# Making the second copy of q's two parts with one DMA per head

**Profiler page.** How to read it: one execution, slowest core, us unless ns; L and a number is a source line. 1 busy time by engine, 2 the same in 40 slices (tenths; PEclk the granted TensorE clock), 3 DMA queues, 4 the chain that set the end, 5 groups by cost and what they waited for, 6 DMA issues and landing times.

```text
span 737.8 us, 9494 instructions
## 1 busy us (share of the span) xinstructions
PE 718.2 (97%) x3566; PEld 634.6 (86%) x3566; DVE 491.1 (67%) x740; ACT 418.4 (57%) x547; POOL 87.9 (12%) x70
## 2 busy tenths in 40 slices
PE   8999799998999999999999999999999999999996
PEld 7655589997999899999999899999999999999995
DVE  3788799998654877798756578687956475553000
ACT  5988567787676646667665655666855551110000
POOL 3333332432323000000000000000000000000000
PEclk9999999999999999999999999999999999999999
DMA  5255368678667676556464466566545435666542
GB/s 126 62 145 133 110 199 269 230 254 252 224 208 248 189 216 189 189 175 209 161 193 148 146 182 203 154 200 194 193 147 175 157 126 209 216 226 238 221 171 76
DMA packets 118238, 135.90 MB, mean 184 GB/s; under 512 B 69328, under 2 KB 94352, under 8 KB 112048
## 3 DMA queue, kind: packets, MB, share of 16 engines
q1 hardware_dynamic: 117232, 131.16, 55.3%
q0 software_dynamic: 960, 4.13, 2.0%
HBM read 104.60 MB, written 30.67 MB: 183 GB/s over the span
## 4 chain that ended last, share of the span: by engine, by line
PE 91%; DMA 3%; ACT 2%; DVE 1%; SPq 1%; issue 1%; POOL 0%; ACTq 0%
PE acc_ps L362 21%; PE acc_ps L363 21%; PE acc_ps L364 21%; PE s_ps L322 4%; PE s_ps L323 4%; PE o_ps L337 4%; PE o_ps L352 4%; PE o_ps L353 4%; PE o_ps L354 4%; DMA qk_nat<-in_k 3%; PE qk_ps L307 2%; PE yt_ps L419 1%; SPq L211 1%; PE o_ps L445 1%; PE acc_ps L322 1%
## 5 line engine op out<-in xcount | busy, mean ns | idle before, releaser
L362 PE MATMUL acc_ps<-x_hi,w_pair 128*128 128x448 f32 x384 | 141.9, 370 | 2.9 <-DVE g_lo L687 2.2
L362 PE MATMUL acc_ps<-g_hi,w_pair 128*128 128x448 f32 x384 | 141.5, 369 | 0.0
L363 PE MATMUL acc_ps<-x_lo,w_pair 128*128 128x448 f32 x384 | 141.1, 368 | 0.0
L364 PE MATMUL acc_ps<-x_hi,w_pair 128*128 128x448 f32 x384 | 141.0, 367 | 0.0
L363 PE MATMUL acc_ps<-g_lo,w_pair 128*128 128x448 f32 x384 | 141.0, 367 | 0.0
L364 PE MATMUL acc_ps<-g_hi,w_pair 128*128 128x448 f32 x384 | 140.8, 367 | 0.0
L623 DVE TENSOR_TENSOR prob_lo<-prob,prob_hi 112x896 fp32r<-112x896 f32 x72 | 81.6, 1134 | 60.7 <-ACT prob_hi L516 60.7
L543 ACT ACTIVATE e_sb<-acc_ps 128x448 f32<-128x448 f32 x64 | 34.9, 545 | 115.4 <-PE acc_ps L364 115.4
L516 ACT CAST prob_hi<-prob 112x896 fp32r<-112x896 f32 x72 | 67.9, 943 | 50.4 <-PE o_ps L354 49.1
L508 ACT ACTIVATE prob<-prob,cap_sb 112x896 f32<-112x896 f32 x84 | 87.8, 1045 | 2.7
L505 ACT ACTIVATE prob<-s_ps,tanh_scale 112x896 f32<-112x896 f32 x78 | 78.6, 1008 | 12.1 <-PE s_ps L323 11.3
(11 more groups left out here) (69 smaller groups left out, 994.2 us busy)
## 6 DMA issues: line engine op xcount, KB each, us to landing
w_pair<-w_split SPq DMA_DIRECT2D x48, 768.0 KB, 4.8
w_pair<-w_split SPq DMA_DIRECT2D x36, 1024.0 KB, 5.0
w_split<-w_pair SPq DMA_DIRECT2D x16, 768.0 KB, 5.3
w_split<-w_pair SPq DMA_DIRECT2D x12, 1024.0 KB, 6.6
w_raw<-in_moe_w_in SPq DMA_DIRECT2D x16, 384.0 KB, 4.0
w_raw<-in_moe_w_out SPq DMA_DIRECT2D x12, 512.0 KB, 4.6
qk_nat<-in_q SPq DMA_DIRECT2D x48, 112.0 KB, 5.0
qk_nat<-in_k SPq DMA_DIRECT2D x48, 112.0 KB, 4.9
```

The lines of the kernel that those rows point to most:

```text
L362: nc.tensor.matmul(acc[:, 0:S], wh, rows_hi(a), start=first and a == 0, stop=False)
L363: nc.tensor.matmul(acc[:, 0:S], wh, rows_lo(a), start=False, stop=False)
L364: last = nc.tensor.matmul(acc[:, 0:S], wl, rows_hi(a), start=False, stop=final and a == blocks[-1])
```

**Timings so far.**

- median of 3 runs: 737.82 us (737.81 to 738.93)
- profiled execution: 739.68 us, its span 737.8 us
- granted TensorE clock, mean of the span: 0.994
- TensorE busy: 718.2 us, 97%
- VectorE busy: 491.1 us, 67%
- ScalarE busy: 418.4 us, 57%
- L605, q's low part (VectorE), 84 in the overlapped rounds and before: 51.8 us, 617 ns each
- L493, second copy of q's high part (ScalarE), 36: 18.9 us, 525 ns each
- SyncE's DMA queue, share of 16 DMA engines: 55.3%

**Reference program.**

```python
scores = cap * np.tanh(np.matmul(q, k.transpose(0, 1, 3, 2)) * scale / cap)
attn = np.exp(scores - scores.max(-1, keepdims=True))
attn = attn / (attn.sum(-1, keepdims=True) + 1e-09)
x = np.matmul(attn, v)                 # heads laid side by side: (1792, 768)
h = x @ w_in                           # 768 -> 2048
g = np.where(h > 0.0, h, np.exp(np.minimum(h, 0.0)) - 1.0)
out = g @ w_out                        # 2048 -> 768
```

**Patch.** From the third overlapped head on (except in rounds whose next head was already handled at the start), ScalarE no longer writes q's high part to partitions 64 to 127 and VectorE no longer computes the low part there. The two parts lie in one buffer, and SyncE issues one DMA from partitions 0 to 63 to 64 to 127 (two rows of 1,792 bytes each on 64 partitions, 224 KB) once the low part is ready. It stands in SyncE's program behind the transfers of the round's first gap and ahead of those of the second. TensorE waits for it before the scores of the head.

```diff
-        q_his = [sb(f"q_his{i}", [P, S], F32R) for i in range(2)]
-        q_los = [sb(f"q_los{i}", [P, S], F32R) for i in range(2)]
+        q_both = [sb(f"q_both{i}", [P, 2, S], F32R) for i in range(2)]
+        q_his = [q_both[i][:, 0, :] for i in range(2)]
+        q_los = [q_both[i][:, 1, :] for i in range(2)]
...
+            def copy_q(n):
+
+                i = n % 2
+                sp.wait_ge(qk_lo_ready, n + 1)
+                sp.dma_start(q_both[i][D:P, :, :].bitcast(F32),
+                             q_both[i][0:D, :, :].bitcast(F32)).then_inc(q_copied[i], 16)
...
-                    for gap in gaps_of(b)[s]:
+                    for part, gap in enumerate(gaps_of(b)[s]):
+                        if part == 1 and H < n < TOTAL - 1:
+                            copy_q(n + 1)
                         for item in gap:
                             weights(b - 1, item)
...
                     pe.wait_ge(qk_lo_ready, n + 1)
                     if n < H:
                         pe.wait_ge(q_doubled, n + 1)
+                    elif n > H + 1:
+                        pe.wait_ge(q_copied[i], 16 * ((n - H) // 2))
...
-                if n >= H:
+                if H <= n <= H + 1:
                     last = nc.scalar.copy(q_his[i][D:P, :], t_ps[0:D, 0:S])
...
-                for rows in (slice(0, D), slice(D, P)):
+                for rows in (slice(0, D), slice(D, P)) if n <= H + 1 else (slice(0, D),):
```

More of the change, by code:

```diff
@@ L136, in attention_feed_forward @@
         q_doubled = sem("q_doubled")
+        q_copied = [sem(f"q_copied{i}") for i in range(2)]
         scores_ready = sem("scores_ready")
```

**Effect.** New time over old: 1.0042, so close to no change.

The kernel with the change takes 741.88 us (median of 6 runs, 741.27 to 742.76) against 738.57 us in the same comparison; the ratio is 1.0042, with a 95% interval of 1.0031 to 1.0053. By the ratio it is slower by about 3.1 us. The profiled execution has a span of 740.6 us.

The account below looks back on a forecast made before the run. The prediction took TensorE, busy 97% of the span, to bound the kernel where the change acts. It summed 737.8 + 3 (short rounds) + 1 (y rounds) to about 741.5 us, with a range of 737.6 to 747.

Parts of the forecast that it names:

- Round 5 of each batch: Short round: low part ready about 345.2, copy lands 348.4 to 349.6, scores began 347.91; TensorE waits 0.5 to 1.7 us.
- 3.2 to 4.4 us that loads and stores of like size had suggested: Copy's landing time after issue, taken from transfers of 224 KB (3.2 us) and 112 KB (4.4 us).
- In the first batch's rounds with chunks of the output `y`: Copy issued behind a 1 MB weight store lands around 203, wanted about 0.4 us after 202.35; perhaps 1 us in all.
- the 6.3 us counted: In the y rounds, the copy issued at about 196.7 us may land around 203.
- Neither lies on the path that sets the end, so I count no gain for them.: Removing ScalarE's copy (about 0.53 us per head) and VectorE's subtraction (about 0.62 us) wins no time.
- the forecast's terms of 3, 1 and 0 us: Waits in three short rounds 5, 3 us; waits in five y rounds, 1 us; gain from relieving ScalarE and VectorE, none.

Follow-up runs that it names:

- relief alone: The change without the copy DMA and TensorE's wait for it, ScalarE and VectorE still relieved; 737.51 us, ratio 0.9983 to the kernel before.
- wait alone: Kernel before, engines making both copies, plus the change's DMA into a spare buffer and TensorE's wait for its landing; 743.75 us, ratio 1.0062.

**Why the prediction was right, and where its reasons were wrong.**

**Outcome.** The forecast was 741.5 us in a range of 737.6 to 747, slower at 0.65; 741.88 us was measured. The total and the mechanism were right: a DMA stands between the low part and the scores of the next head, and TensorE waits for it. The main cause of the measured outcome is that wait. With ScalarE and VectorE working as before, and the DMA and the wait for its landing added, the kernel took 743.75 us, a ratio of 1.0062; with the relief of the engines, no DMA and the second copy left out it took 737.51 us, 0.9983; the change as a whole is at 1.0042. Nearly all of the waiting is in the first batch of overlapped rounds: with the DMA in the other two alone the kernel took 738.53 us, for 738.97 us of the kernel before in that comparison. That the total came out within 0.4 us is in part luck, as the terms below show. The kernel before also took 738.57 us in this comparison and not the 737.8 us that the forecast starts from, and the forecast's own sum, 737.8 + 3 + 1, gives 741.8 and not 741.5.

**Round 5 of each batch (one hidden chunk in its gaps) is short: 0.5 to 1.7 us three times, say 3 us.** This term was too large for the second and third batch, and of the wrong place as a whole. In those two batches the copy landed in 2.9 us, less than the 3.2 to 4.4 us that loads and stores of like size had suggested, and TensorE lost about 0.3 us each time. With the DMA in the second and third batch alone the ratio is 0.9991 (0.9975 to 1.0007), so that these two waits are no more than what the relief wins. Only the short round of the first batch costs much. There the copy took 5.3 us beside loads of q, k and v, and its wait of 0.79 us comes on top of a wait of 3.15 us for the loads, while the granted clock is low; the delay against the kernel before grew by 1.6 us in the round that starts with these waits, round 6. About half of it is the wait, and about half, 0.8 us, the longer stretch at the low clock, for which the forecast had no term. The three short rounds cost 2.1 us in all, clock included, for 3 forecast.

**In the first batch's rounds with chunks of the output `y`, where the copy is issued behind a store of weights, 0 to 1 us in each of five, perhaps 1 us in all.** The place was right and the size somewhat small. The waits were 0.19 and 0.56 us in the profiled execution, besides smaller ones, and the delay grew by 1.4 us from round 7 to round 11. Issuing the copy ahead of the weights' store in the first batch alone brought the ratio from 1.0042 to 1.0016, about 1.9 us, though that also moved the copies of its earlier rounds. The landing was longer than the 6.3 us counted: 7.2 and 7.5 us for the two copies that TensorE waited for longest there.

**"Neither lies on the path that sets the end, so I count no gain for them."** This step failed. It says of the copy taken from ScalarE and the subtraction taken from VectorE that they win no time. The row of 0.8 us of waits for ScalarE at the scores was read as too small to matter, but it was on the path: the relief alone won 1.3 us (ratio 0.9983, 0.9967 to 0.9998), and in the trace two waits of 0.4 us are gone, and the two rounds that held them, the last of the first two batches, are 0.7 us shorter each. Taken together, the forecast's terms of 3, 1 and 0 us came to 2.1, 1.4 and -1.3 in the profiled executions. What it has no term for, a stretched VectorE step (1.4 us) and a longer wait for the loads (0.3 us), made up most of the rest there.

**What was not foreseen.** That the landing depends on what else is in flight. In the first batch the median was 6.1 us, in the later ones 3.0. Issued by ScalarE on a queue of its own the copies still took 5.3 us in the first batch, and 5.7 us in the later ones, where they now met a fetch of weights. That kernel took 739.8 us (1.0014), about the time of the one with the copies ahead of the store (739.95 us). In both the copies of the crowded rounds were issued earlier in the round and landed sooner than with the change, and no wait was left there; no run parts the two effects.

**What stays open.** What makes the clock stay low for longer at the start of round 6. Leaving this one head of 34 to the engines gave 740.88 us (1.0014, 0.9998 to 1.0030), about 2 us won by the ratio, but its profiled execution had the same low clock, with a longer wait for the loads of q and k (3.71 us) and none for a copy. No run issued the DMA without TensorE's wait, so what its traffic costs by slowing the loads of q and k is not known: that wait at round 6 was 2.40 to 2.81 us in the three kernels without copies in the first batch, and 2.88 to 3.71 us in the five with them. The first batch's delay in the profiled execution also includes 0.87 us of waiting for a VectorE step stretched from 0.63 to 2.31 us beside a GpSimd step. With the relief alone there were three such stretched steps and no such wait, and the time fell, so that this is not the cause of the slowdown. It cost 1.4 us in that one execution, and in which others it does is not known.

**What to carry to other kernels.**

A copy by DMA that replaces work of two idle-enough engines is not free when its landing is waited for: price it from the issue, not from the data's readiness, and take the landing time from the stretch in question, since here the same 224 KB took 2.7 us in a quiet moment and up to 7.5 us beside the weights' loads and stores. Where a copy must go through a shared queue, put its issue ahead of the large transfers, or use it only at moments when nothing large is in flight (here, ahead of the fetches of the later batches). And a small wait in the list of the engine that bounds the kernel can be worth more than its length: two rounds with 0.8 us of waits for ScalarE became 1.3 us shorter.

**What the runs showed of the hardware.**

The granted clock went, in the main, with the length of TensorE's idle time at the start of round 6 of the first batch. In the eight profiled executions the two waits there (for the loads, and for the copy), the mean granted clock from 160 to 190 us, and the time from round 6's transposition to that of round 7 were:

| kernel | waits, us | clock | round 6, us |
|---|---|---|---|
| relief alone | 2.40 | 0.94 | 15.81 |
| DMA from the second batch on | 2.63 | 1.00 | 14.25 |
| before | 2.81 | 0.94 | 15.82 |
| copies by ScalarE | 3.17 + 0.47 | 0.89 | 17.87 |
| one head by the engines | 3.71 | 0.89 | 16.96 |
| wait alone | 2.93 + 0.93 | 0.89 | 18.11 |
| the change | 3.15 + 0.79 | 0.89 | 17.39 |
| copy ahead of the store | 2.88 + 1.53 | 0.89 | 18.63 |

The five longer idle times all stand beside the lowest clock; of the three shorter ones, that at full clock is not the shortest. At half clock the first product of the scores with q's low part took 0.57 us, and the same one in the execution at full clock 0.36 us. The last column holds the wait for the copy and not that for the loads. Without the wait for the copy the round takes 14.25 us at 1.00, 15.8 us at 0.94, and 16.6 to 17.4 us at 0.89. The kernel at 1.00 makes the first batch as the kernel before does. So the clock costs 1.6 us in this round in the kernel before, and 0.8 us more with the change, as much as the wait for the copy itself. That is read from one execution of each kernel, and no run changed the clock alone.

VectorE's subtraction of two operands in SBUF took 0.63 us by itself and 2.31 us when it started 0.02 us after a GpSimd subtraction, which ended at 151.16 us; it ended at 151.64. The Trainium skill, "SBUF — State Buffer", section "Who interferes with whom", says that such an instruction of VectorE contends with a GpSimd instruction that reads SBUF, and the section "SBUF: two separate sides" that the one which starts second is blocked until the other has finished; the trace agrees in the main: 0.48 us were left behind GpSimd's end, a little less than the 0.63 us that the step takes by itself. All eleven such steps of the eight traces ended 0.48 or 0.49 us behind GpSimd's end, whether they had started 0.02 or 0.43 us behind its start.
